# GpSimd's token-tile subtractions issued as two operations of 384 columns in place of one of 768

### What does this kernel compute?

```python
out_d = sm_attn(q_d, k_d, v_d)                       # tokens pooled by 4
out_up = np.repeat(out_d, factor, axis=2)
scores = np.where(mask, scale * q @ k.T, -1e9)       # |i - j| < 4
attn_out = out_up + softmax(scores) @ v
x = attn_out as (2304, 512)
x = (sigmoid(x @ w_gate) * (x @ w_val)) @ w_out      # layer 1
g = x @ w_gate2
x = (g * sigmoid(g) * (x @ w_val2)) @ w_out2         # layer 2
```

### Which lines change?

Each of the two GpSimd operations on 128 x (2 x 384) elements becomes two operations on 128 x 384 elements, one for each of the two chunks. The semaphore is still raised once, by the second one. Values, waits and order of the work stay as they were; 31 instructions become 62.

```diff
                 m = B_ORDER[n]
                 pool.wait_ge(b_hi, MATS * p + n + 1)
-                nc.gpsimd.tensor_tensor(b_mat[p % 2][:, 1, m], b_source(m), b_mat[p % 2][:, 0, m].bitcast(F32),
-                                        ALU.subtract).then_inc(b_lo, 1)
+                for c in range(2):
+                    last = nc.gpsimd.tensor_tensor(b_mat[p % 2][:, 1, m, c], b_source(m)[:, c],
+                                                   b_mat[p % 2][:, 0, m, c].bitcast(F32), ALU.subtract)
+                last.then_inc(b_lo, 1)
...
                 dst, a, b = ((x11, x12, x11), (x12, x22, x12), (x22, x22, x11), (x21, x21, x22))[n]
-                nc.gpsimd.tensor_tensor(dst, a, b, ALU.subtract).then_inc(t_sum, 1)
+                for c in range(2):
+                    last = nc.gpsimd.tensor_tensor(dst[:, c], a[:, c], b[:, c], ALU.subtract)
+                last.then_inc(t_sum, 1)
```

### What does the profiler show before the change?

The page is one execution under the profiler, slowest core; times in us unless marked ns, Lnnn a source line. Parts: engine busy times, 40 slices in busy tenths (PEclk is TensorE's granted clock), DMA queues, the critical chain, the costliest instruction groups (busy, mean ns, idle before and its releaser), DMA issues.

```text
span 1007.7 us, 16894 instructions
## 1 busy us (share of the span) xinstructions
PE 971.4 (96%) x6202; PEld 940.1 (93%) x6202; DVE 754.5 (75%) x1286; ACT 341.3 (34%) x862; POOL 309.5 (31%) x251
## 2 busy tenths in 40 slices
PE   7599979999999999999999999999999999999998
PEld 5488767999999999999999999999999999999997
DVE  4479995877776767767777678788787777777776
ACT  4578876444321212112122234433122221111111
POOL 3543472888840110000200367987002000000000
PEclk9899979999999999999999999999999999999999
DMA  6134626787788665577555597765975555765552
GB/s 235 49 123 167 207 74 245 272 318 267 272 300 331 220 229 223 189 267 256 227 220 190 191 327 305 267 258 220 360 255 229 219 191 188 261 241 218 189 188 84
DMA packets 41399, 228.58 MB, mean 227 GB/s; under 512 B 4336, under 2 KB 4336, under 8 KB 32112
## 3 DMA queue, kind: packets, MB, share of 16 engines
q1 hardware_dynamic: 41328, 227.63, 61.0%
HBM read 156.84 MB, written 70.78 MB: 226 GB/s over the span
## 4 chain that ended last, share of the span: by engine, by line
PE 79%; DVE 2%; issue 1%; ACT 0%; DVEq 0%
PE ps L1043 17%; PE ps L1045 16%; PE ps L1044 16%; PE ps L1052 10%; PE ps L1054 10%; PE ps L1053 10%; DVE b_mat L771 0%; DVE ps L844 0%; DVE h_mat L781 0%; DVE y_sum L797 0%; ACT h_mat L661 0%; DVE value L842 0%; DVE ps L839 0%; DVE gate L833 0%; DVE u L813 0%
## 5 line engine op out<-in xcount | busy, mean ns | idle before, releaser
L1043 PE MATMUL ps<-b_mat,a_mat 128*128 128x384 f32 x1008 | 337.3, 335 | 2.0 <-issue 1.8
L1044 PE MATMUL ps<-b_mat,a_mat 128*128 128x384 f32 x1008 | 336.8, 334 | 0.0
L1045 PE MATMUL ps<-b_mat,a_mat 128*128 128x384 f32 x1008 | 336.7, 334 | 0.0
L1052 PE MATMUL ps<-h_mat,o_mat 128*128 128x384 f32 x576 | 193.0, 335 | 3.5 <-DVE h_mat L781 1.9
L654 ACT ACTIVATE ps<-gate 128x768 f32<-128x768 f32 x72 | 58.8, 817 | 405.1 <-DVE gate L833 405.1
L1054 PE MATMUL ps<-h_mat,o_mat 128*128 128x384 f32 x576 | 192.4, 334 | 0.0
L1053 PE MATMUL ps<-h_mat,o_mat 128*128 128x384 f32 x576 | 192.4, 334 | 0.0
L1043 PEld LDWEIGHTS ps<-b_mat,a_mat 128*128 128x128 f32 x1008 | 189.2, 188 | 3.3 <-issue 2.8
L1044 PEld LDWEIGHTS ps<-b_mat,a_mat 128*128 128x128 f32 x1008 | 189.2, 188 | 0.0
L1045 PEld LDWEIGHTS ps<-b_mat,a_mat 128*128 128x128 f32 x1008 | 189.2, 188 | 0.0
L797 DVE TENSOR_TENSOR y_sum<-ps,y_sum 128x384 f32<-128x384 f32 x240 | 132.8, 554 | 65.3 <-PE ps L1054 65.3
(11 more groups left out here) (86 smaller groups left out, 1195.2 us busy)
## 6 DMA issues: line engine op xcount, KB each, us to landing
a_mat<-a_kept SPq DMA_DIRECT2D x48, 1792.0 KB, 7.3
a_kept<-a_mat SPq DMA_DIRECT2D x24, 1792.0 KB, 7.7
o_mat<-o_kept SPq DMA_DIRECT2D x48, 512.0 KB, 7.6
a_raw<-in_w_in SPq DMA_DIRECT2D x24, 512.0 KB, 3.6
o_kept<-o_mat SPq DMA_DIRECT2D x24, 512.0 KB, 3.9
qk_in<-in_qk_t SPq DMA_DIRECT2D x16, 576.0 KB, 4.3
x_raw<-activations SPq DMA_DIRECT2D x6, 1536.0 KB, 11.4
o_raw<-in_w_out SPq DMA_DIRECT2D x24, 256.0 KB, 3.0
```

The source lines that it names most:

```text
L1043: nc.tensor.matmul(dst, w[:, 0, :], x[:, 0, :], start=(c == 0), stop=False)
L1044: nc.tensor.matmul(dst, w[:, 0, :], x[:, 1, :], start=False, stop=False)
L1045: last = nc.tensor.matmul(dst, w[:, 1, :], x[:, 0, :], start=False, stop=(c == 1))
L1052: nc.tensor.matmul(dst, w[:, 0, :], x[:, 0, :], start=start, stop=False)
```

### What were the times without the change?

| | |
|---|---|
| median of 3 runs | 1005.61 us |
| the three runs | 1002.79, 1005.61, 1005.89 us |
| the profiled execution | 1009.5 us, span 1007.7 us |
| mean granted TensorE clock | 0.986 |
| TensorE matmul busy | 971.4 us (96%) |
| VectorE busy | 754.5 us (75%) |
| ScalarE busy | 341.3 us (34%) |
| GpSimd busy | 309.5 us (31%), 251 instructions |
| GpSimd low parts, 768 columns | 7, median 1814 ns, starting at 118.4 to 165.8 us |
| GpSimd sums, 768 columns | 24, median 1848 ns, starting at 131.1 to 769.5 us |

### Did it help?

Change in run time: -0.34%.

| | before | after |
|---|---|---|
| median | 1006.06 us (16 runs) | 1002.97 us (16 runs) |
| lowest, highest | 1002.79, 1007.48 | 999.25, 1005.50 |
| profiled execution, span | 1009.5, 1007.7 us | 1002.46, 1000.7 us |
| VectorE busy | 754.5 us | 750.0 us |
| GpSimd busy | 309.5 us, 251 instr. | 314.5 us, 282 instr. |

The ratio is 0.9966, 95% interval [0.9955, 0.9977]: faster by 0.34%, some 3 us. The two spans differ by 7.0 us, more than the medians. Of this, 1.85 us lie before 117 us, where no instruction is changed and only the start differs from launch to launch; they are left out of the account.

The account below looks back on a forecast made before the run. It took TensorE to bound the gated layers (nothing counted) and VectorE the end of attention, where half of some 9 us of waiting is saved and a third of that lost: 3 us, from 1005.6 to 1002.4 us, range 997.5 to 1007.

Parts of the forecast that it names:

- A collision lasts at most half as long: End of attention, two normalizations beside two GpSimd sums of 768 columns: 3.06 us of waiting should become about 1.5 us.
- Three such stretches: End of attention: some 9 us of VectorE waiting, half saved, a third of that lost again; 3 us of path.
- VectorE is the limit from about 118 to 168 us: End of attention: VectorE busy 4.86 us of 5, waiting out a whole GpSimd instruction per operation with two SBUF inputs.
- up to 3 us more: End of attention: extra gain if TensorE is fed well enough to keep its clock, which falls to 0.56.
- the other side: Low clock moves where TensorE limits, or GpSimd's queue delays last units: about 4 us added, 1009 us; slower by over 0.3%: 0.13.
- Two halves cost GpSimd 0.17 us more than one whole: End of attention: two 384-column operations against one of 768; over 11 operations 1.9 us of GpSimd time, off the path.
- In the gated layers TensorE is the limit: Gated layers: TensorE busy 60.00 us of 60, the 20 later sums run beside it, so nothing is counted.

### Why was the prediction right?

Forecast were 1002.4 us, by 3 us saved at the end of attention. Measured were 1002.97 against 1006.06 us, ratio 0.9966 [0.9955, 0.9977]. The mechanism held, but the agreement of the number is in part luck: some 2 us came from the end of attention (1.8 us by the ratio with only that part in halves), and about 1 us from the gated layers (1.2 us in the traces), where the forecast counted nothing. By the runs alone this division is not shown, since their intervals are as wide as the parts.

The main cause: at the end of attention VectorE is mostly the limit, and each of its operations with two inputs in SBUF waits for the GpSimd instruction in progress to end. Halves shorten that wait. Four findings carry this. With GpSimd's 11 operations for the first pass cut to a few columns, the kernel took 997.6 us, 8.3 us less, so the collisions were there to be shortened. With only these 11 in halves it took 1003.7 us, ratio 0.9982 [0.9969, 0.9996]. With the first two low parts and the first two sums merged into instructions of 1536 columns it took 1008.8 us, ratio 1.0021 [1.0006, 1.0036], so at equal columns the length of one instruction matters. And in the traces, the unit of attention that holds the first sums fell from 14.3 to 10.7 us, by just as much as the waits of VectorE's operations in it, which fell from 7.4 to 3.8 us, while VectorE was idle for 0.24 us of it in both. The Trainium skill, in "SBUF — State Buffer", section "Who interferes with whom", says that a VectorE instruction with two SBUF inputs contends with a GpSimd instruction that reads SBUF, and that the port pair they share is an exclusive lock. The traces agree: the pair of normalizations beside two sums took 4.31 us in place of 1.25, and the reductions that read PSUM kept their 1.16 to 1.17 us.

Point by point:

- *A collision lasts at most half as long; the pair of normalizations waits 1.5 us in place of 3.06.* Right: it took 2.69 us in place of 4.31, which is 1.44 us over the free 1.25.
- *Three such stretches, 9 us of waiting, half saved, a third of that lost again.* Right only in the sum. The waiting was 13.3 us, not 9, and fell by only 1.2 us, to 12.1, in the trace of the change, and by 2.6 us, to 10.7, in that with only the first pass in halves. One unit fell by 3.6 us; in the next, normalizations that had run free took 0.92 and 1.50 us in place of 0.41 and 0.75. Most of the halving was given back, not a third. And 3 us less than 1005.6 is 1002.6, not the 1002.4 us that were forecast.
- *VectorE is the limit from about 118 to 168 us.* Only for the first two units. Of the 50.7 us, VectorE was idle for 7.6, nearly all of it in the later units, waiting for TensorE.
- *If TensorE is fed well enough to keep its clock, up to 3 us more.* This was put as an extra; it is part of the 3 us. Time at 1.2 GHz fell from 13.7 to 10.2 us, and VectorE's idle time from 7.6 to 5.9 us: a wait of 2.46 us for a TensorE at half its clock is gone. In part this came back: the last unit took 10.0 us in place of 8.8, with the clock low there for 6.8 us in place of 3.4, the way in which the forecast could have ended on the other side.
- *Two halves cost GpSimd 0.17 us more than one whole, off the path.* About right: the last low part took 1.95 us in two halves; the whole ones had a median of 1.81 us.
- *In the gated layers TensorE is the limit, so nothing is counted there.* The step that failed. TensorE is busy 60.00 us of 60 where GpSimd is idle, but the sums fall into steps where it can wait for the chain over VectorE and ScalarE. VectorE's low part was held up there, once by a whole sum (2.51 us in place of 1.09) and once by a 512-column GpSimd operation (2.06 in place of 1.26), and TensorE lost 0.4 and 0.8 us. With the later sums in halves both losses are gone, in three traces of three; with whole ones they stand in five of five. The time of the kernel with these sums alone in halves is 1004.57 us, ratio 0.9991 [0.9978, 1.0004], which fits with 1.2 us and with nothing.

What stays open is the division of the stretch's gain between the direct waits and the clock. In the traces hold-ups fell by 1.2 us and VectorE's idle time by 1.7 us, but two traces with the same instructions in this stretch differ by 1.8 us with where the clock is low. Extra matmuls meant to hold the clock held it only with halves (1001.4 us) and not with whole operations (1009.9 us).

### What carries over to other kernels?

Where VectorE is the limit, price GpSimd work beside it by the length of one instruction and by how many two-input SBUF operations of VectorE it meets, not by GpSimd's busy time. Dividing the GpSimd instruction lets VectorE in sooner, but the queue then reaches further and meets operations that ran free: here 1.6 us less waiting at one pair, and 3.6 us less in its unit, became 1.2 us less over the whole stretch. TensorE busy for 60 of 60 us in one stretch does not speak for the steps in which GpSimd works. Compare the start of the same matmul in two traces, counted from the same point: a loss of 0.4 us showed there that was hardly to be seen as a wait in TensorE's timeline.

### What did the hardware show unexpectedly?

VectorE's tiny operations are held up like the large ones: one of 116 x 8 elements took 1.54 us in before, where the same form took 0.15 us free.

```profile
129.48 1.54 DVE L699 SCALAR_TENSOR_TENSOR total_eps<-total,repeats 116x8 f32<-116x8 f32 x1
...
154.57 0.15 DVE L699 SCALAR_TENSOR_TENSOR total_eps<-total,repeats 116x8 f32<-116x8 f32 x1
```

Adding matmuls did not keep the granted clock up with whole GpSimd operations (13.6 us at 1.2 GHz in the stretch, as without them), and cost 2.8 us (1009.85 us, ratio 1.0028 [1.0009, 1.0048]); with halves the same matmuls went with a clock of 1.00 throughout the stretch. One trace each.
